# Query products moved from GpSimd to VectorE, with a reordered front and end, in a fused attention and feed-forward kernel

**Profile.** How to read it: one execution, slowest core, us unless ns; L and a number is a source line. 1 busy time by engine, 2 the same in 40 slices (tenths; PEclk the granted TensorE clock), 3 DMA queues, 4 the chain that set the end, 5 groups by cost and what they waited for, 6 DMA issues and landing times.

```text
span 580.0 us, 10964 instructions
## 1 busy us (share of the span) xinstructions
PE 568.7 (98%) x3796; PEld 557.9 (96%) x3796; DVE 438.9 (76%) x673; ACT 336.1 (58%) x674; POOL 38.0 (7%) x46
## 2 busy tenths in 40 slices
PE   7999999999999999999999999999999999999996
PEld 7998999999999999999999999999999999999996
DVE  7989989867698867698867656867667767767665
ACT  3666766645556544556544546566466556656554
POOL 5101001001011001001001000000000000000000
PEclk9999999999999999999999999999999999999999
DMA  8951262412222322222210051501101202001002
GB/s 188 292 147 31 51 176 74 114 52 63 80 74 70 97 66 61 81 65 79 81 41 0 0 190 66 195 15 37 46 22 62 81 1 84 1 1 54 28 2 85
DMA packets 29090, 42.89 MB, mean 74 GB/s; under 512 B 3568, under 2 KB 21360, under 8 KB 29040
## 3 DMA queue, kind: packets, MB, share of 16 engines
q1 hardware_dynamic: 25584, 37.58, 22.4%
q10 hardware_dynamic: 3456, 4.72, 2.3%
HBM read 32.85 MB, written 9.44 MB: 73 GB/s over the span
## 4 chain that ended last, share of the span: by engine, by line
PE 55%; DVE 23%; ACT 14%; issue 7%; POOL 0%; DVEq 0%; ACTq 0%
PE ps_mm L105 13%; PE ps_mm L107 12%; PE ps_mm L106 12%; DVE cv L884 6%; DVE gate L893 5%; DVE cv L887 5%; ACT cv L627 5%; ACT gate L634 4%; PE ps_scores L1002 4%; PE ps_y L1030 3%; PE ps_y L1031 3%; PE ps_y L1029 3%; ACT h L618 3%; PE ps_update L1019 2%; PE ps_knat L1008 2%
## 5 line engine op out<-in xcount | busy, mean ns | idle before, releaser
L105 PE MATMUL ps_mm<-xm_k,wk 128*128 128x384 f32 x192 | 66.6, 347 | 0.0
L105 PE MATMUL ps_mm<-sqs,wv 128*128 128x384 f32 x192 | 64.9, 338 | 0.5 <-issue 0.5
L107 PE MATMUL ps_mm<-sqs,wv 128*128 128x384 f32 x192 | 64.5, 336 | 0.0
L106 PE MATMUL ps_mm<-sqs,wv 128*128 128x384 f32 x192 | 64.5, 336 | 0.0
L107 PE MATMUL ps_mm<-xm_k,wk 128*128 128x384 f32 x192 | 64.5, 336 | 0.0
L106 PE MATMUL ps_mm<-xm_k,wk 128*128 128x384 f32 x192 | 64.5, 336 | 0.0
L634 ACT ACTIVATE gate<-cv 128x768 f32<-128x768 f32 (+1 forms) x33 | 27.3, 828 | 59.4 <-DVE cv L887 55.8
L837 DVE TENSOR_TENSOR sq<-relu 128x384 f32<-128x384 f32 x64 | 35.3, 552 | 31.1 <-ACT relu L687 29.5
L899 DVE TENSOR_TENSOR gs<-gate,gs 128x768 fp32r<-128x768 f32 (+1 forms) x33 | 30.8, 934 | 28.9 <-ACT gs L640 28.9
L687 ACT ACTIVATE relu<-ps_mm 128x384 f32<-128x384 f32 x64 | 31.4, 491 | 36.3 <-PE ps_mm L107 34.5
L842 DVE TENSOR_TENSOR sqs<-sq,sqs 128x384 fp32r<-128x384 f32 x64 | 45.3, 708 | 6.6 <-ACT sqs L568 5.9
(11 more groups left out here) (146 smaller groups left out, 1572.8 us busy)
## 6 DMA issues: line engine op xcount, KB each, us to landing
raw<-in_qka SPq DMA_DIRECT2D x48, 192.0 KB, 3.6
vz<-in_v SPq DMA_DIRECT2D x24, 288.0 KB, 3.2
raw<-in_qka SPq DMA_DIRECT2D x48, 96.0 KB, 2.8
x_scratch<-rs ACTq DMA_DIRECT2D x24, 192.0 KB, 2.0
x<-x_scratch SPq DMA_DIRECT2D x12, 384.0 KB, 4.4
out_y<-ys SPq DMA_DIRECT2D x24, 192.0 KB, 2.1
sq_landing<-in_w_k SPq DMA_DIRECT2D x3, 512.0 KB, 8.4
stage<-in_w_in SPq DMA_DIRECT2D x3, 512.0 KB, 5.8
```

The source lines that it names most:

```text
L105: nc.tensor.matmul(out_ap, w_hi, x_hi, start=first, stop=False)
L106: nc.tensor.matmul(out_ap, w_hi, x_lo, start=False, stop=False)
L107: return nc.tensor.matmul(out_ap, w_lo, x_hi, start=False, stop=last)
```

**Timings so far.**

| what | value |
|---|---|
| time, median of 3 runs | 584.45 us |
| profiled execution, its time and its span | 584.47 us, 580.0 us |
| TensorE (PE) busy | 568.7 us (98%) |
| VectorE (DVE) busy | 438.9 us (76%) |
| ScalarE (ACT) busy | 336.1 us (58%) |
| GpSimd (POOL) busy | 38.0 us (7%) |
| GpSimd's query product (L499) | 24 of them, 31.6 us, 1318 ns each |
| granted TensorE clock | 0.999 |
| chain that ended last | PE 55%, DVE 23%, ACT 14%, issue 7% |

**Computes.**

```python
# attention, state (B, H, 48, 48)
state = alpha[:, :, t, :, None] * state + einsum('bhd,bhe->bhde', k[:, :, t], v[:, :, t])
y[:, :, t] = einsum('bhd,bhde->bhe', q[:, :, t], state)
# first block, x is y as (B, S, 384); x_prev is x one step back
xk = mu_k * x + (1.0 - mu_k) * x_prev
xr = mu_r * x + (1.0 - mu_r) * x_prev
k = maximum(xk @ w_k, 0.0)
v = k * k @ w_v
x = sigmoid(xr @ w_r) * v
# second block, a convolution of 3 taps along the sequence
h = maximum(x @ w_in, 0.0)
out = (h * sigmoid(conv(h, conv_w))) @ w_out
```

**Change tried.** The query product of every chunk is done by VectorE at the end of its preparation, and GpSimd has no work in the passes. In the front, the state's scaling of chunk 2 (G 2) and one weight remainder (3) come behind the first mixes, the wait for probs_zeros stands at the first use of probs, the strips of w_v are taken in order, and of the 24 filler matmuls after A2 of chunk 2, 4 are left, with 5 of 512 columns and 4 of 256 behind them that read the high part of w_r. At the end, the last two hidden strips come half an add_to_outs earlier.

```diff
-         ("A2", 1), ("G", 1), ("D", 3), ("A2", 2), ("G", 2), ("X", 0), ("X", 1), ("X", 2), ("R", 0), ("A1", 3), ("X", 3),
+         ("A2", 1), ("G", 1), ("D", 3), ("A2", 2), ("X", 0), ("X", 1), ("X", 2), ("R", 0), ("A1", 3), ("G", 2), ("X", 3),
...
-LOW_STEPS_DVE = {("G", 1): (0, 1, 2), ("G", 2): (3,), ("X", 2): (4, 5), ("Q", 7): tuple(range(6, 14))}
+LOW_STEPS_DVE = {("G", 1): (0, 1, 2), ("X", 2): (3, 4, 5), ("Q", 7): tuple(range(6, 14))}
...
-WARMING = {("D", 0): 25, ("A1", 0): 4, ("A2", 2): 24}
+WARMING = {("D", 0): 25, ("A1", 0): 4, ("A2", 2): 4}
...
-                    + [(wv, g, DM, strips[g]) for g in (6, 7, *range(6))])
+                    + [(wv, g, DM, strips[g]) for g in range(GF)])
...
-                def queries(b, c):
-                    qds = qd[c % 3]
-                    hold(pool, decay_done, b, NC, c + 1)
-                    nc.gpsimd.tensor_tensor(qds[:, :, 1:GAP], head_rows(raw[c % 3], 0), qds[:, :, 1:GAP],
-                                            ALU.mult).then_inc(qd_done, 1)
...
-                    dve.wait_ge(probs_zeros, 1)
                     nc.vector.memset(over_sum[:, :], 0.0).then_inc(over_added, 1)
...
                     nc.vector.tensor_tensor_scan(row(qd[c % 3]), before, row(seeds), 1.0,
                                                  ALU.mult, ALU.add).then_inc(decay_done, 1)
+                    hold(dve, decay_done, b, NC, c + 1)
+                    nc.vector.tensor_tensor(qd[c % 3][:, :, 1:GAP], head_rows(raw[c % 3], 0), qd[c % 3][:, :, 1:GAP],
+                                            ALU.mult).then_inc(qd_done, 1)
 
                 def probs_keep(b, c):
                     hold(dve, scores_done, b, NC, c + 1)
                     hold(dve, y_done, b, NC, c - 1)
+                    if isinstance(b, int) and c == 0:
+                        dve.wait_ge(probs_zeros, 1)
...
+                def warm_wide():
+
+                    pe.wait_ge(w_hi_done, GD)
+                    moving = wr[0][:, :, :].rearrange("k g m -> k (g m)")
+                    for width, count in ((512, 5), (256, 4)):
+                        for _ in range(count):
+                            nc.tensor.matmul(ps_mm[NBANK - 1][:, 0:width], wr[0][:, 0, 0:P], moving[:, 0:width], start=True,
+                                             stop=True)
...
                             warm(WARMING.get((kind, n), 0))
+                            if (kind, n) == ("A2", 2):
+                                warm_wide()
...
                 for i in range(HEAD, NH - 1):
                     hidden(i)
-                    if i < NH - 2:
+                    if i < NH - 3:
                         add_to_outs(i - LAG)
-                add_to_outs(NH - 2 - LAG, range(GD))
+                    elif i == NH - 3:
+                        add_to_outs(i - LAG, range(GD))
+                    else:
+                        add_to_outs(i - 1 - LAG, range(GD, 6))
                 hidden(NH - 1)
...
-                add_to_outs(NH - 2 - LAG, range(GD, 6))
-                for i in range(NH - 1 - LAG, NH):
+                for i in range(NH - 2 - LAG, NH):
                     add_to_outs(i)
```

**Effect.** Change in run time: +0.26%.

The changed kernel took 586.13 us (median of 20 executions, 584.1 to 587.62) where the kernel before took 584.27 us (20 executions, 583.51 to 585.37): a ratio of 1.0026, with a 95% interval of 1.0018 to 1.0034. It is slower. (Ratios here are estimates over all executions and can differ a little from the quotient of the two medians, which is 1.0032 here.)

The account below looks back on a forecast made before the run. VectorE was taken as the limit up to the first feed-forward tile, TensorE through the passes. Front 1.0 us earlier, passes 0 and end 0 gave 583.4 us, 8 times in 10 between 582.0 and 585.2.

Parts of the forecast that it names:

- The front brings the first tile 1.0 us earlier: Up to the first feed-forward tile, on VectorE: 1.6 - 2.6 + 0.7 + 1.3 = 1.0 us earlier.
- The wait on VectorE: In the front, before the clearing of over_sum: VectorE loses a wait of 2.06 us, counted as 1.6 us gained.
- the four products: In the front: VectorE gains four query products before the first tile, 0.66 us each, counted as 2.6 us lost.
- the lost contention: In the front: a key product no longer shares access with GpSimd, 0.66 us instead of 1.39, counted as 0.7 us gained.
- The operations moved behind the first mixes: In the front: state scaling and one weight remainder give 2.3 us, perhaps 1.0 lost to ScalarE's mix parts; 1.3 us gained.
- The filler becomes half as long and so no longer stands in the way: Before the first tile: TensorE's filler of 5.52 us becomes about half of that and no longer stands in the way.
- The twenty further products in the passes cost nothing, as VectorE is free for 16 us in 80: In the passes: 13 us of products over some 300 go to VectorE, which has 16 us free in 80; counted 0.
- About as much contention leaves as work comes: In the passes, on VectorE: about as much contention leaves as the 13 us of added products; counted 0.
- The reordered end brings nothing: At the end: hidden tiles come forward, but no ScalarE and VectorE operation delivering the gated values TensorE awaits 1.1 us; counted 0.
- The way to the slower side, new waits at releases of banks, 586.0 us: In the passes: products delay VectorE's PSUM bank releases, 0.66 us in perhaps four places; chance of slower by over 0.2%: 0.19.

**Why the prediction was wrong.**

The change made the kernel slower by 1.86 us, 586.13 against 584.27. The larger part is TensorE's clock. Seven executions of the changed kernel kept a granted clock of 1.0 and had a median of 584.63 us, inside the predicted range; 13 of 20 did not, and they add 586.13 - 584.63 = 1.5 us to the median. In the profiled execution the clock fell to 0.50, 1.2 instead of 2.4 GHz, behind two gaps on TensorE that the change had made. One is 1.48 us before the first feed-forward tile, which the shortened filler no longer covers. The other is at the start of the second batch: VectorE's added query product stands in front of the product that frees a PSUM bank, and TensorE waits 1.77 us there instead of 0.28. That wait also takes back the lead of about 1 us from the front, so that at a full clock the kernel was no faster either.

With the bank freed ahead of the chunk's preparation and the first gap filled, and nothing else altered, the kernel took 582.91 us (582.64 to 583.5), 0.21% less than before the change, with no fall of the clock in eleven executions. With the gap filled alone it took 585.0 us, with the bank freed early alone 583.34, and in these two kernels the clock was below 0.999 in 5 of 11 and in 5 of 12 executions (in the kernel before, in 5 of 34). That the 582.91 us owe anything to the move of the products is not shown: with them back on GpSimd and the rest of the change kept, the first tile came 1.13 us earlier and the kernel took 583.15 us, and that kernel with the bank freed early and the gap filled was not tried.

The shares can be told apart. At a clock of 0.999 or more, the changed kernel took 584.63 us and the one with the bank freed early 582.96: the wait is worth 1.7 us. With the gap filled in both it is 584.69 against 582.91, 1.8 us. Of the falls, the one at the front had cost 1.45 us by 41 us, but later waits took up more than half of it: from the first tile to the second batch's first R tile TensorE needed 46.83 us, against 46.23 us in the kernel with only the bank freed early, which had the same gap and no fall. That leaves 0.6 us; the fall at the bank cost 1.54. Together that is 2.1 us, near the 2.3 us by which the nine executions with the profiled one's clock of 0.994 (586.94 us) lie above those at a full clock.

Point by point:

- *The front brings the first tile 1.0 us earlier.* The sum was right, 0.96 us (32.51 against 33.47), but two errors cancelled in it. The wait on VectorE, the four products and the lost contention were to make VectorE 0.3 us later in sum; it came to the product that adds chunk 2's update to the state 0.91 us later. The operations moved behind the first mixes were to give 1.3 us; they gave 1.88, since ScalarE's mix parts held the first mix back by 0.38 us and not by 1.0. That product, before and after:

```profile
28.58 0.72 DVE L807 TENSOR_TENSOR grown<-ps_update,state 48x192 f32<-48x192 f32 x2
```

```profile
29.49 0.72 DVE L784 TENSOR_TENSOR grown<-ps_update,state 48x192 f32<-48x192 f32 x2
```

What failed is that this lead was carried on to the end of the kernel: at the bank TensorE had already waited 0.28 us for VectorE before the change, and a lead of TensorE alone was lost there.

- *The filler becomes half as long and so no longer stands in the way.* This step failed. It did get out of the way, by 1.48 us too much, and the prediction counted that idle time as free. It is free as long as the clock holds: with the bank freed early, the kernel took 582.96 us at a full clock with the gap and 582.91 without it. But in the profiled execution the clock fell to 0.50 behind it, and by 41 us the lead of 0.96 us had become a delay of 0.49. With six more wide filler matmuls the same stretch ran at 1.00 and TensorE was 1.3 us ahead of the kernel before.
- *The twenty further products in the passes cost nothing, as VectorE is free for 16 us in 80.* This step failed at one place and held everywhere else. A share of busy time is an average; at 79 to 84 us VectorE was working without a gap, and the release of the bank stood behind the preparation and its new product. It came 1.29 us later: 0.55 us because VectorE reached the preparation later, the rest because of the product. (In the kernel with the filler lengthened alone, whose clock held at the front, VectorE was not late there, and the wait was still 1.77 us, because TensorE came 1.13 us earlier.) Behind that place the products cost nothing: from the second batch's first K tile to the last matmul it is 489.90 us before the change, 489.73 after it, and 489.88 with the bank freed early and the gap filled, with all products still on VectorE.
- *About as much contention leaves as work comes.* Right in the sum: the products take 16.6 us, and VectorE's busy time grew by 2.6, so some 14 us of contention left.
- *The reordered end brings nothing.* Right: the last strip's second half enters the loop through ScalarE and VectorE 2.68 us later than before (570.29 against 567.61) and the last matmul comes 2.68 us later. TensorE's waits for gated values of 1.1 us became one of 0.92 us for ScalarE's read of a hidden strip.
- *The way to the slower side, new waits at releases of banks, 586.0 us.* The kind of wait was right, and it was given too little weight. That the number was met, 586.0 against 586.13, is luck: it was counted as 0.66 us at each of four places, and it was 1.49 us at one; the clock, which the prediction did not count at all, made up the rest.

Where the lost contention sat, in VectorE's groups by shape, before and after:

```profile
L842 DVE TENSOR_TENSOR sqs<-sq,sqs 128x384 fp32r<-128x384 f32 x64 | 45.3, 708 | 6.6 <-ACT sqs L568 5.9
```

```profile
L819 DVE TENSOR_TENSOR sqs<-sq,sqs 128x384 fp32r<-128x384 f32 x64 | 35.4, 553 | 8.1 <-ACT sqs L541 7.4
...
L760 DVE TENSOR_TENSOR qd<-raw,qd 112x512 f32<-112x512 f32 x24 | 16.6, 692 | 0.8
```

The mean of the low part of the square (sqs) fell from 708 to 553 ns once GpSimd had no products beside it, 9.9 us of 64 operations, and with the query products given back to GpSimd it was 707 ns again. The Trainium skill, "SBUF — State Buffer", section "Who interferes with whom", says that a VectorE `tensor_tensor` with both inputs in SBUF contends with GpSimd's reads, and calls the port pair that the two share an exclusive lock. The trace agrees on the contention: a key product took 1.39 us beside GpSimd's product and 0.69 us without it.

**What to carry to other kernels.**

Before work is added to an engine with spare time, look for the instruction on it that another engine is waiting for, at the stretch where the adding engine has no gaps, and put the release ahead of the new work; here that order alone was worth 1.7 us. A lead on one engine counts only up to the next place where it waits for another, so ask whether that other engine leads too. When TensorE's filler is shortened, it should still reach the first real matmul: here the idle gap itself cost nothing, but in some executions the clock was at half behind it. When the executions of a kernel spread by more than those of the kernel before, sort them by granted clock before explaining a profile.

**What the runs showed of the hardware.**

Behind a gap on TensorE of 1.5 to 1.8 us the granted clock could fall to 0.50 for some 3 us, but it did not each time: behind a gap of 1.77 us it fell in the changed kernel's profile and stayed at 1.00 in that of the kernel with more filler, and behind a gap of 1.48 or 1.49 us it fell in one profile and not in another. With both gaps the clock was below 0.999 in 13 of 20 executions, with one of them in 5 of 11 (the bank's) and 5 of 12 (the front's), with neither in none of 11; with the products back on GpSimd and gaps of 1.86 and 0.98 us it was in 6 of 12; the kernel before, without these gaps, had it in 5 of 34, at 0.996 or 0.997 and a median of 584.66 against 583.92 us. Only for the changed kernel does a profile show where the clock fell; for the others these are counts alone. The Trainium skill, "TensorE: Matmul & The Clock Gate", section "Part 1: The HAM clock gate (the "warmup" mystery)", states that the gate has two states, 1.2 and 2.4 GHz, and that activity is what releases the lower one. The rows agree with 0.50 and 1.00 as the two levels, and the clock rose again while TensorE was busy (2.00 of 2 us between 34 and 36 us). What decides whether a gap of this length brings a fall was not tried and stays open.
